# An attention, token-mixing and expert kernel: plain float32 products in halves of the TensorE array for the expert scores and values

### Which function is being tuned?

```python
# B, S, D, E, Hd = 4, 576, 512, 4, 64
logits = x @ w_gate
topk = np.argpartition(-logits, K, axis=-1)[..., :K]      # K = 2
...
for e in range(E):
    q = x @ wq[e]
    k = x @ wk[e]
    v = x @ wv[e]
    scores = scale * (q @ k.transpose(0, 2, 1))
    scores = np.where(causal, -1000000000.0, scores)
    scores = scores - scores.max(-1, keepdims=True)
    a = np.exp(scores)
    a /= a.sum(-1, keepdims=True) + 1e-09
    ye = a @ v @ wo[e]
    for kk in range(K):
        mask = topk[:, :, kk] == e
        out += mask[..., None] * w[:, :, kk:kk + 1] * ye
```

### Which lines change?

The scores and the values of the experts become one plain float32 product each. For the scores, the two experts of a pair lie in the two row halves of the array (64 rows each); in the last step each writes its own 64 partitions. For the values, each expert writes its own half of the output partitions from 64 columns of `vp`, in place of two zero-padded 128-column operands. The split into high and low parts of queries, keys, values and turned probabilities goes away, with four buffers for them and their memsets; the turned probabilities `pT` get two buffers (by pair), and ScalarE and VectorE copy one expert's turned block each. The value products are ordinary members of the dense ring of banks 4 and 5. Their first part, of 256 query columns, is done in step 0 of the next pair, and the second, of 320, in step 1; `choose`, `weigh` and `scales` come ahead of them in the order, and `normalize` after `turn_p` of step 1. The projections (`proj_qk`, `proj_v`, `proj_out`) keep their three products. The core of the diff:

```diff
--- before.py
+++ after.py
@@ -49,6 +49,7 @@
 NTOK = ST + KT
 NWC1 = MT * 3
 
+DENSE = ("proj_qk", "proj_v", "proj_out", "expert_values")
 T0, T1, O0, O1, TOKB = 2, 3, 5, 6, (4, 7)
 PA, PB = 4, 5
 TURN = (6, 7)
...
@@ -192,38 +193,39 @@
         if n == 0:
             fill = [q[0:1], q[1:3], q[3:4] + v[1:2], v[2:4], v[4:5]]
         elif not odd:
-            fill = [q[0:1], q[1:3], q[3:4] + v[0:1], v[1:3], v[3:5]]
+            fill = [q[0:2], q[2:3], q[3:4] + v[0:1], v[1:3], v[3:5]]
         elif n < end:
-            fill = [o[0:1], o[1:3], q[0:2], q[2:4], o[3:5]]
+            fill = [o[0:2], o[2:3], q[0:2], q[2:4], o[3:5]]
         else:
-            fill = [o[0:1], o[1:3], o[3:5], [], []]
+            fill = [o[0:2], o[2:4], o[4:5], [], []]
         for i in range(ST):
             if i + 1 < ST:
                 steps.append(("expert_scores", n, i + 1))
             elif n < end:
                 steps.append(("expert_scores", n + 1, 0))
             steps += fill[i][0:1]
+            if i == 0 and n:
+                if odd:
+                    steps += [("choose", b), ("weigh", b)]
+                steps.append(("scales", n - 1, 0, ST))
+                steps += [("expert_values", n - 1, 0), ("take_values", n - 1, 0)]
             if i == 0:
                 steps += x
-                if n:
-                    steps += [(g, b - 1 + odd) for g in ("choose", "weigh") if odd]
-                    steps += [("expert_values", n - 1, z, e) for z in range(2) for e in range(2)]
-                    steps.append(("take_values", n - 1))
             if i == 1 and n:
-                steps += [("scales", n - 1, 0, ST)]
-                steps += [("turn_scales", n - 1, z) for z in range(2)] + [("normalize", n - 1)]
+                steps += [("turn_scales", n - 1, z) for z in range(2)]
+                steps += [("expert_values", n - 1, 1), ("take_values", n - 1, 1)]
             steps += fill[i][1:]
             if n == end and i == 2:
                 steps.append(("scales", n, 0, 2))
             if n == end and i == 3:
-                steps += [("turn_scales", n, 0)] + [("expert_values", n, 0, e) for e in range(2)]
-                steps.append(("normalize_end", 0))
+                steps += [("turn_scales", n, 0), ("expert_values", n, 0), ("normalize_end", 0)]
+            steps.append(("turn_p", n, i))
+            if i == 1 and n:
+                steps.append(("normalize", n - 1))
             if not odd and i == ST - 1:
                 steps.append(("compare", b))
-            steps.append(("turn_p", n, i))
     steps += [("scales", end, 2, ST), ("proj_out", B - 1, 0), ("proj_out", B - 1, 1)]
-    steps += [("turn_scales", end, 1)] + [("expert_values", end, 1, e) for e in range(2)]
-    steps.append(("normalize_end", 1))
+    steps += [("turn_scales", end, 1), ("expert_values", end, 1), ("normalize_end", 1)]
     return steps + [("proj_out", B - 1, s) for s in range(2, ST)]
 
...
@@ -290,11 +292,9 @@
             else:
                 for e in range(2):
                     take(("tile", tile_at(n, i, e)), t + e)
-        elif kind == "expert_values" and step[3] == 0:
-            take(("AB"[step[2]], step[1]), (PA, PB)[step[2]])
         elif kind == "proj_out" and step[1] == B - 1:
             take(step, step[2] % 4)
-        elif kind in ("proj_qk", "proj_v", "proj_out"):
+        elif kind in DENSE:
             take(step, (PA, PB)[dense])
             dense ^= 1
         elif kind == "turn_p":
...
 
 
-        (uh, ul, vph, vpl, woh, wol, nmx, sums, lg, cmp_, cmp2, rank, gw, gmax, scl, tri, tri2
+        (uh, ul, vp, woh, wol, nmx, sums, lg, cmp_, cmp2, rank, gw, gmax, scl, tri, tri2
          ), end3 = place(
             at_w1, ("uh", [P, MT, S], F32R), ("ul", [P, MT, S], F32R),
-            ("vph", [P, ST, NE, P], F32R), ("vpl", [P, ST, NE, P], F32R),
+            ("vp", [P, ST, NE * HD], F32),
             ("woh", [P, 2, DM], F32R), ("wol", [P, 2, DM], F32R),
             ("nmx", [P, 4], F32), ("sums", [P, 2, ST, 2], F32), ("lg", [P, ST, NE], F32),
             ("cmp_", [P, ST, NE, NE], F32), ("cmp2", [P, ST, NE, NE], F32),
             ("rank", [P, ST, NE], F32), ("gw", [P, ST, NE], F32), ("gmax", [P, ST], F32),
             ("scl", [P, ST, 2], F32), ("tri", [P, NE, NE], F32), ("tri2", [P, NE, NE], F32))
 
-        (qh, ql, kh, kl, qeh, qel, pTh, pTl, oh, ol, p_e, outs, ot, scT, scw), end4 = place(
+        (qs, ks, pT, oh, ol, p_e, outs, ot, scT, scw), end4 = place(
             at_free,
-            ("qh", [P, 2, S], F32R), ("ql", [P, 2, S], F32R),
-            ("kh", [P, 2, S], F32R), ("kl", [P, 2, S], F32R),
-            ("qeh", [P, 2, 2, LAST], F32R), ("qel", [P, 2, 2, LAST], F32R),
-            ("pTh", [P, 2, PT_COLS], F32R), ("pTl", [P, 2, PT_COLS], F32R),
+            ("qs", [P, 2, S], F32), ("ks", [P, 2, S], F32), ("pT", [P, 2, 2, PT_COLS], F32),
             ("oh", [P, 4, S], F32R), ("ol", [P, 4, S], F32R),
             ("p_e", [P, 4, S], F32), ("outs", [P, 2, DM], F32),
             ("ot", [P, S], F32), ("scT", [P, S], F32), ("scw", [P, ST, 2, HD], F32))
...
@@ -855,23 +832,25 @@
             def expert_scores(n, i):
                 q, t = n % 2, score_bank(n, i)
                 if i == 0:
+                    pe.wait_ge(*drained["proj_qk", n, 1])
                     pe.wait_ge(*drained["proj_qk", n, 3])
                 for e in tiles(i):
                     bank_free(("tile", tile_at(n, i, e)))
                 if i < ST - 1:
                     qc, kc = slice(i * P, (i + 1) * P), slice(0, width(i))
-                    for x, y, first in ((qh, kh, True), (qh, kl, False), (ql, kh, False)):
-                        for e in range(2):
-                            half = slice(64 * e, 64 * e + HD)
-                            mm(psum[:, t + e, kc], x[half, q, qc], y[half, q, kc], first, False)
+                    for e in range(2):
+                        half = slice(64 * e, 64 * e + HD)
+                        mm(psum[:, t + e, kc], qs[half, q, qc], ks[half, q, kc], True, False)
                     for e in range(2):
                         mm(psum[:, t + e, qc], ident16[:, :], causal16[:, :], False, True
                            ).then_inc(es_done, 1)
                 else:
-                    qeh_, qel_ = (x[:, q, :, :].rearrange("p e q -> p (e q)") for x in (qeh, qel))
                     for z in range(2):
                         kc = slice(z * HALF, (z + 1) * HALF)
-                        three(psum[:, t + z, 0:HALF], qeh_, qel_, kh[:, q, kc], kl[:, q, kc], True, z == 0)
+                        for e in range(2):
+                            half = slice(64 * e, 64 * e + HD)
+                            mm(psum[half, t + z, 0:HALF], qs[half, q, i * P:S], ks[half, q, kc],
+                               True, z == 0)
                     mm(psum[:, t + 1, HALF - LAST:HALF], ident16[:, :], causalE[:, :], False, True
                        ).then_inc(es_done, 1)
 
...
-            def expert_values(n, z, e):
-                b, ex, t = n // 2, 2 * (n % 2) + e, (PA, PB)[z]
-                if e == 0:
-                    for x in range(2 if z == 0 else 1):
-                        pe.wait_ge(*drained["turned", tile_at(n, 1 if z == 0 else ST - 1, x)])
-                    bank_free(("AB"[z], n))
-                jobs = value_jobs(t)
+            def expert_values(n, z):
+
+                b, t = n // 2, bank["expert_values", n, z]
+                for x in range(2 if z == 0 else 1):
+                    pe.wait_ge(*drained["turned", tile_at(n, 1 if z == 0 else ST - 1, x)])
+                bank_free(("expert_values", n, z))
+                jobs = value_jobs(z)
                 for y, (k, c0, c1, o0, o1) in enumerate(jobs):
-                    if n % 2 == 0 and e == 0:
-                        pe.wait_ge(v_lo, pv_at(b, k))
+                    if n % 2 == 0:
+                        pe.wait_ge(*drained["proj_v", b, k])
+                    kw = rows(k)
                     q = slice(k * S + c0, k * S + c1) if k < ST - 1 else slice(k * S, PT_COLS)
-                    done = three(psum[:, t, o0:o1], vph[:, k, ex, :], vpl[:, k, ex, :],
-                                 pTh[:, e, q], pTl[:, e, q],
-                                 e == 0 and y == 0, e == 1 and y == len(jobs) - 1)
+                    for e in range(2):
+                        ex = 2 * (n % 2) + e
+                        done = mm(psum[64 * e:64 * e + HD, t, o0:o1], vp[0:kw, k, ex * HD:(ex + 1) * HD],
+                                  pT[0:kw, n % 2, e, q], y == 0, y == len(jobs) - 1)
                 done.then_inc(ev_done, 1)
...
             def proj_qk(n, c):
-                (h_, _, scale), _, cols = qk_chunk(n, c)
-                act.wait_ge(pqk_done, 4 * n + c + 1)
-                if n == c == 0:
-                    act.wait_ge(ch2_done, MT * NCHUNK)
-                    act.wait_ge(made4, 1)
-                if n > 1 and c == 0:
-                    act.wait_ge(es_done, TPP * (n - 1))
```

(145 more changed lines are left out.)

### What does the profiler show before the change?

How to read it: one execution, slowest core, us unless ns; L and a number is a source line. 1 busy time by engine, 2 the same in 40 slices (tenths; PEclk the granted TensorE clock), 3 DMA queues, 4 the chain that set the end, 5 groups by cost and what they waited for, 6 DMA issues and landing times.

```text
span 765.3 us, 16141 instructions
## 1 busy us (share of the span) xinstructions
PE 713.0 (93%) x6764; PEld 649.1 (85%) x6764; DVE 329.2 (43%) x748; ACT 247.7 (32%) x728; POOL 177.3 (23%) x212
## 2 busy tenths in 40 slices
PE   7898999999999999999999999997988999798886
PEld 4566878889999999999999999997777878687765
DVE  4556575745361261302212123156435545553552
ACT  2454354543150211202102012053534444253351
POOL 5586565620030040000000004204111401411010
PEclk8889999999999999999999999999989999998999
DMA  8766454203040000000000000000000000010011
GB/s 225 197 194 182 115 168 127 84 21 111 1 138 0 1 1 1 1 1 1 0 1 1 1 1 28 1 1 1 1 1 15 28 21 2 27 35 1 15 49 63
DMA packets 34919, 35.66 MB, mean 47 GB/s; under 512 B 2656, under 2 KB 24352, under 8 KB 34848
## 3 DMA queue, kind: packets, MB, share of 16 engines
q1 hardware_dynamic: 34848, 34.64, 14.9%
HBM read 29.91 MB, written 4.72 MB: 45 GB/s over the span
## 4 chain that ended last, share of the span: by engine, by line
PE 83%; DVE 8%; issue 4%; ACT 3%; POOL 1%; DMA 0%; DVEq 0%; ACTq 0%; POOLq 0%
PE psum L671 76%; PE psum L890 2%; PE psum L736 1%; PE psum L723 1%; DVE nmx L1360 1%; PE psum L916 1%; DVE scw L1395 1%; ACT pTh L951 1%; PE psum L771 1%; DVE pTl L1158 1%; PE psum L731 1%; ACT p_e L1096 1%; DVE xl L1158 1%; DVE outs L1426 0%; ACT p_pool L966 0%
## 5 line engine op out<-in xcount | busy, mean ns | idle before, releaser
L1044 ACT ACTIVATE hh<-psum 128x384 fp32r<-128x384 f32 x72 | 35.4, 492 | 235.3 <-PE psum L671 235.2
L671 PE MATMUL psum<-uch,wc1h 128*128 128x384 f32 x288 | 96.7, 336 | 0.0
L671 PE MATMUL psum<-uch,wc1l 128*128 128x384 f32 x288 | 96.2, 334 | 0.0
L671 PE MATMUL psum<-ucl,wc1h 128*128 128x384 f32 x288 | 96.2, 334 | 0.0
L671 PE MATMUL psum<-hh,wc2h 128*128 128x384 f32 x288 | 96.2, 334 | 0.0
L671 PE MATMUL psum<-hl,wc2h 128*128 128x384 f32 x288 | 96.2, 334 | 0.0
L671 PE MATMUL psum<-hh,wc2l 128*128 128x384 f32 x288 | 96.2, 334 | 0.0
L1242 DVE SCALAR_TENSOR_TENSOR hl<-psum,hh 128x384 fp32r<-128x384 f32 x72 | 40.1, 557 | 110.1 <-ACT hh L1044 110.1
L1277 DVE TENSOR_TENSOR U<-psum,U 128x384 f32<-128x384 f32 x24 | 13.4, 556 | 107.9 <-PE psum L671 107.9
L1096 ACT ACTIVATE p_e<-psum,nmx 128x128 f32<-128x128 f32 (+4 forms) x72 | 39.1, 548 | 48.9 <-DVE nmx L1360 48.9
L671 PEld LDWEIGHTS psum<-uch,wc1h 128*128 128x128 f32 x288 | 54.1, 188 | 0.3
(11 more groups left out here) (180 smaller groups left out, 1645.1 us busy)
## 6 DMA issues: line engine op xcount, KB each, us to landing
v_win<-v SPq DMA_DIRECT2D x64, 80.0 KB
k_in<-kT SPq DMA_DIRECT2D x16, 291.0 KB, 4.4
q_in<-qT SPq DMA_DIRECT2D x16, 288.0 KB, 3.5
v_rows<-v SPq DMA_DIRECT2D x32, 144.0 KB
out<-outs SPq DMA_DIRECT2D x16, 256.0 KB, 2.0
wc1l_raw<-w_ch SPq DMA_DIRECT2D x12, 256.0 KB, 3.4
wc2l_raw<-w_ch SPq DMA_DIRECT2D x12, 256.0 KB, 3.9
wpl_raw<-w_proj SPq DMA_DIRECT2D x4, 386.0 KB, 5.9
```

The lines of the kernel that those rows point to most:

```text
L671: return pe.matmul(o, lhsT, rhs, start=first, stop=last, skip_group_check=True)
L1044: act.activation(hh[:, m, :], psum[:, bank["ch1", z, m], 0:CHUNK], ACT.Relu).then_inc(hh_done, 1)
```

### How fast was the old version?

| | before |
|---|---|
| time, median of 2 runs | 765.97 us (765.61 to 766.34) |
| profiled execution, its own time | 767.18 us |
| its span | 765.3 us |
| TensorE busy (matmul), share of span | 713.0 us, 93% |
| TensorE weight loads | 649.1 us, 85% |
| VectorE | 329.2 us, 43% |
| ScalarE | 247.7 us, 32% |
| GpSimd | 177.3 us, 23% |
| DMA moved | 35.66 MB, mean 47 GB/s |
| chain that ended last, by engine | PE 83%, DVE 8%, issue 4%, ACT 3%, POOL 1% |

### What did the forecast say?

The prediction took TensorE's work and idle time in the expert stage as the bound. From 766 us it took 21 (values), added 4 (scores), took 18 (waits, some clock) and added 3 (new waits): 734 us, range 719 to 750.

### Did it help?

Run time went down by 5.2%.

The changed kernel takes 727.16 us (median of 11 runs, 720.33 to 731.05) beside 767.35 us for the kernel before (10 runs). The ratio is 0.9476, with a 95% interval of 0.9443 to 0.951: faster by 5.2%, some 40 us.

A forecast was written before the change was run, and what follows sets the result against it.

The forecast's parts named there:

- What bounds: Expert stage: TensorE is the limit, busy 203 of 240 us, so its work and its 37 idle us count.
- Values: Expert value products: array halves overlap, a pair goes from about 5.3 to 2.7 us, saving 21 us over eight pairs.
- Scores: Expert score products: three terms of 0.23 us become one plain product of about 0.85 us, costing 4 us in all.
- Waits and clock: TensorE's waits for scale factors (14.6 us) and the output copy's bank (9.9 us): 18 us taken back, some of it clock.
- New waits: TensorE in the expert stage: 3 us allowed for new waits in shorter steps.
- The values over two steps: Expert stage order: the values' second part comes a step later, one reason for the 18 us taken back from waits.
- The other side: Halves do not overlap, values cost as before, scores double, waits give little back: about 775 us; slower by over 2%, 0.05.

### Why was the prediction right, and which terms were off?

The main cause of the 40 us is the plain float32 products in halves of the TensorE array, with the single copies of their operands that go with them: with these alone, in the old order and with the old value banks, the kernel took 737.58 us (ratio 0.9572), 33 us less than before. The place of the gates and scale factors ahead of the values and the ring of banks, put into the kernel before alone, gave 14 us (756.86 us, ratio 0.9821). On top of the products the whole new order gave 7 us. I predicted 734 us, with a range of 719 to 750, and the kernel took 727.16 us. What bounds the stage, the overlap and the direction of every term came as I said; the total came closer than its terms, because the values saved 3 us less than I had put down and the waits with the clock about 12 us more. One of my reasons for fewer waits, the second value part a step later, had no share that a run shows. Step by step:

- *What bounds.* I said that TensorE's work and its idle time count. They did: the expert stage shrank by 41.3 us, of which TensorE's busy time gave 21.7 us and its idle time 19.6 us. I read the stage from 525 us on; it begins at 494 us (271 us in all, not 240), and the first pair was left out. That pair hardly waits, so hardly a wait was missed by that.
- *Values.* I said that the halves overlap, that a pair goes from 5.3 to 2.7 us, and that this saves 21 us. The halves overlap: with the products of one expert issued before those of the other, the second part took 4.75 us in place of 2.42, and the kernel 747.24 us, 19 us more. The Trainium skill, "TensorEngine Tiling (Array Packing)", Key Properties, says that different tiles of the array can load and multiply in parallel; this trace agrees for two halves of the output partitions. The size was a little off: the new products measured 3.2 us a pair, 1.0 ns a column where I had estimated 0.8 to 0.9 from a short group of products in the pooled attention. At the full clock the saving was 2.2 us a pair (5.4 to 3.2), 18 us in all.
- *The overlap is what makes the plain product pay.* A float32 product cost 1.95 ns a column without a neighbour in the other half (4.75 us for 2432 columns), and the three products of parts together 1.65 ns (2.0 us for 1216 columns). So without the overlap the second part of the values took 4.75 us, more than the 4.0 us of both experts' products of parts that it replaces. The Trainium skill, "FP8 and Floating Point Precision", TensorE Precision Notes, counts four passes of the array for a true float32 product; the 1.95 ns beside 0.46 ns for one product of parts (0.13 us for 288 columns) agree with that, at about four times.
- *Scores.* I said 0.5 us more a pair, 4 us in all. From start to start, with 512 columns they went from about 0.9 us (three terms) to 1.06 us, and the last row block, whose products before were already of full height, from 0.89 us (609.48 to 610.37) to 1.12 us (567.76 to 568.88). The five row blocks of a pair add up to 3.54 us before (0.48, 0.56, 0.72, 0.89, 0.89) and 4.08 us after (0.42, 0.63, 0.85, 1.06, 1.12), 0.54 us more. This term was right.
- *Waits and clock.* This term was too small. I took back 18 us, with the clock in it, and gave 3 us to new waits, 15 us net, where the stage shows about 27 us: the idle time alone fell by 19.6 us, net of a new wait of 8.6 us. The clock came on top: the stage's mean went from 0.94 to 0.97. With the two levels 0.5 and 1, that is 12% of 271 us or 33 us at the lower level before, and 6% of 230 us or 14 us after, which is worth up to 9 us by estimate. It fits the busy time: values -18 us and scores +4 us make 14 of the 21.7 us, and about 8 remain. It fits the unchanged work too: the records of the 384 projection products of 288 columns, the same in both kernels, last 316 ns on average before and 299 ns after. I had put the clock inside the 18 us, when the trace of before had a 3.07 us wait with products at half pace behind it (0.24 us apart in place of 0.13).
- *New waits.* I allowed 3 us, and one wait alone was 8.6 us, for a turned copy that VectorE makes behind four casts. GpSimd's subtractions beside them stretched the casts from 1.56 to 3.98 us. With the subtractions held until the casts are done the wait is 1.7 us and the kernel takes 718.92 us (ratio 0.9343), 10 us less than the changed kernel.
- *The values over two steps.* I counted the values' second part coming a step later among the reasons for fewer waits. With both parts back in one step the kernel took 726.74 us (ratio 0.9449), the same within the intervals. What took waits away was two things of about equal size: with the products and single copies alone, by which VectorE and ScalarE have less to do (in the changed kernel 26 us each in the stage), TensorE's idle time fell by 11.5 us, and with the scale factors ahead and the ring of banks alone by 10.3 us. Other small moves of the new order, of `normalize` and of the dense work, were not tried alone.
- *The other side.* I gave 775 us if the halves did not overlap and the waits gave back little. The run without the overlap in the values took 747.24 us, because the waits went all the same; the scores kept their overlap in it, so the whole of that case was not tried.

### What carries over to other kernels?

A float32 product that fills only half of the array's rows or columns should be issued in turns with its neighbour in the other half, product by product; here the plain product then beat three products of rounded parts, and without the turns it lost in the group of ten (4.75 us beside 4.0). Count an operand's split as a cost to the waits too: with the plain products, without the second copy and its engine-to-engine step, TensorE was idle for 11 us less before any step was moved. Price a wait of a few microseconds with the slow clock that may stand behind it.

### What did the runs show of the hardware that was not expected?

- A VectorE cast from SBUF to SBUF (128x576, 0.45 us alone) takes up to 1.68 us while GpSimd runs a subtraction of the same size (about 1.5 us each), that is, as long as one of GpSimd's instructions. The Trainium skill, "SBUF — State Buffer", Who interferes with whom, states the rule: VectorE and GpSimd share a pair of ports under an exclusive lock that one instruction holds to its end, and a cast can take it. The trace agrees. In the kernel before, four such casts took 1.54 us although the subtractions also began 0.52 us after the first cast; why they were spared there stays open. What paid there were two operations on 20 and 5 elements a partition right behind them: 1.14 and 1.12 us each beside 0.18 and 0.17 us in the changed kernel, where they run ahead of the subtractions.
- Issuing one expert after the other doubled a group of ten products (2.42 to 4.75 us) and left a group of four untouched (0.87 and 0.88 us). In the group of four, two products of one half stand ahead of two of the other, and they seem to have overlapped still; in the group of ten it is five ahead of five. How far ahead TensorE takes the other half's work was not measured.
